# Gathers before the clearing, tokens before the weights: reordering the start of two stages of an attention and expert kernel

## The diff under test

In the expert stage, GpSimd issues the first four gathers before it clears `acc`, and no longer waits for the one-hot rows; VectorE waits for the cleared `acc` only at the first addition. The prefetch of the last layer's weights is issued after the first two gathers have landed. The table `sent` is made in four quarters, each before its quarter of `at_row`, and TensorE waits for a quarter at a time. TensorE transposes the first tile alone ahead of the first up product, and the second tile behind it.

In the last layer the first four token tiles get a PSUM bank each (before, they shared two), all four are split before any weight, and the three up matrices are split in pieces of two feature tiles (256 columns in each of the three row blocks) in the order in which the products need them. TensorE waits for one piece per matrix at each second feature tile.

```diff
--- before.py
+++ after.py
@@ -962,12 +962,14 @@
         def _(sp):
             for e in range(2):
                 load_expert(sp, e)
-            for dst, src in prefetch:
-                sp.dma_start(dst, src).then_inc(s["wl_in"], 16)
             sp.wait_ge(s["planned"], 1)
             for e in range(2):
                 sp.wait_ge(w_in[e], 32)
                 sp.sem_inc(s["expert_in"], 1)
+            for n in range(2):
+                sp.wait_ge(gathered[n], 16)
+            for dst, src in prefetch:
+                sp.dma_start(dst, src).then_inc(s["wl_in"], 16)
             for e in range(E - 2):
 
                 before = sp.value_load(plan[0:1, 2, e:e + 1], min_val=1, max_val=VISITS)
@@ -979,10 +981,10 @@
 
         @block.gpsimd
         def _(pool):
-            pool.wait_ge(s["rows_ok"], 4)
-            nc.gpsimd.memset(acc[:], 0.0).then_inc(s["acc_zero"], 1)
             pool.wait_ge(s["tokens_ok"], 1)
             for n in range(NT):
+                if n == NX:
+                    nc.gpsimd.memset(acc[:], 0.0).then_inc(s["acc_zero"], 1)
                 if n >= NX:
                     pool.wait_ge(s["xT_ok"], n - NX + 1)
                 pool.indirect_dma_start(out=xs[:, n % NX, :], out_offset=None, in_=y_dram,
@@ -1078,9 +1080,10 @@
             link(nc.vector.tensor_scalar(slot_a[:], slot_a[:], ROUND, ROUND, ALU.add, ALU.subtract))
             link(nc.vector.scalar_tensor_tensor(out=slot_b[:], in0=slot_a[:], scalar=-float(P), in1=slot_f[:], op0=ALU.mult, op1=ALU.add))
             link(nc.vector.tensor_tensor(in_col[:], cvec[:, 128:128 + NT].unsqueeze(1).broadcast_to([P, NT, NT]), over(slot_a[:], NT), ALU.is_equal))
-            nc.vector.tensor_tensor(sent[:], in_col[:].unsqueeze(2).broadcast_to([P, NT, 3, NT]), aux[:].unsqueeze(3).broadcast_to([P, NT, 3, NT]), ALU.mult).then_inc(s["sent_ok"], 1)
             for part in range(4):
                 own = slice(part * NT // 4, (part + 1) * NT // 4)
+                shape = [P, NT // 4, 3, NT]
+                nc.vector.tensor_tensor(sent[:, own], in_col[:, own].unsqueeze(2).broadcast_to(shape), aux[:, own].unsqueeze(3).broadcast_to(shape), ALU.mult).then_inc(s["sent_ok"], 1)
                 iota = cvec[:, 128:256].unsqueeze(1).broadcast_to([P, NT // 4, P])
                 nc.vector.tensor_tensor(at_row[:, own], iota, over(slot_b[:, own], P), ALU.is_equal).then_inc(s["rows_ok"], 1)
             dve.wait_ge(s["sorted_ok"], 1)
@@ -1103,7 +1106,6 @@
             nc.vector.tensor_copy(plan[:, 2, 0:E - 1], at_exp[:]).then_inc(s["planned"], 1)
             dve.wait_ge(s["saux_ok"], 1)
             dve.wait_ge(s["planned"], 1)
-            dve.wait_ge(s["acc_zero"], 1)
 
             def hidden_low(v):
                 p = v % 2
@@ -1129,6 +1131,8 @@
                                                in1=saux[:, 1, bass.ds(tile, 1)], op0=ALU.is_equal, op1=ALU.mult).then_inc(s["weigh_ok"], 1)
                 dve.wait_ge(s["down_ok"], v + 1)
                 dve.wait_ge(s["weigh_ok"], v + 1)
+                if isinstance(v, int) and v == 0:
+                    dve.wait_ge(s["acc_zero"], 1)
                 a = acc[:, bass.ds(tile * DM, DM)]
                 nc.vector.scalar_tensor_tensor(out=a, in0=banks[4 + v % 2][:, 0:DM], scalar=wm[:, 0:1], in1=a, op0=ALU.mult, op1=ALU.add).then_inc(s["added"], 1)
 
@@ -1153,9 +1157,9 @@
             nc.tensor.matmul(banks[1][:, 0:NT * E], cmat[:, 2, :], picks, start=True, stop=True).then_inc(s["ranked"], 1)
 
             fill(11)
-            pe.wait_ge(s["sent_ok"], 1)
             for n in range(NT):
                 if n % (NT // 4) == 0:
+                    pe.wait_ge(s["sent_ok"], n // (NT // 4) + 1)
                     pe.wait_ge(s["rows_ok"], n // (NT // 4) + 1)
                 ins = nc.tensor.matmul(banks[2][:, 0:3 * NT], at_row[:, n], sent[:, n].rearrange("p c n -> p (c n)"), start=(n == 0), stop=(n == NT - 1))
             ins.then_inc(s["sorted_ok"], 1)
@@ -1166,9 +1170,8 @@
                 ins.then_inc(s["xT_ok"], 1)
 
             fill(7)
-            for n in range(2):
-                pe.wait_ge(gathered[n], 16)
-                tile_in(n, 6 + n)
+            pe.wait_ge(gathered[0], 16)
+            tile_in(0, 6)
             pe.wait_ge(s["planned"], 1)
             pe.wait_ge(s["saux_ok"], 1)
 
@@ -1220,6 +1223,8 @@
                 ins.then_inc(s["down_ok"], 1)
 
             up(0, 0, None, 0)
+            pe.wait_ge(gathered[1], 16)
+            tile_in(1, 7)
             up(1, 1, 2, 2)
             down(0, 0)
             up(2, 0, 3, 3)
@@ -1266,9 +1271,18 @@
         out_st = [s["out_st0"], s["out_st1"]]
         ident = cmat[:, 0, :]
 
+        def piece(w, k):
+
+            if k >= 9:
+                part = slice((k - 9) * WC, (k - 8) * WC)
+                return w[3][:, part] if isinstance(w, list) else w[:, 3, part]
+            m, pair = k % 3, slice(k // 3 * 2 * P, (k // 3 + 1) * 2 * P)
+            whole = w[m][:] if isinstance(w, list) else w[:, m]
+            return whole.rearrange("p (c f) -> p c f", c=KD)[:, :, pair]
+
         def z_bank(n):
 
-            return 5 if n < GT and n % 2 else 6
+            return (6, 5, 4, 7)[n] if n < GT else 6
 
         block = ctx.enter_context(nc.Block())
 
@@ -1299,13 +1313,11 @@
                 nc.scalar.activation(zT[:, :, t * P:(t + 1) * P], banks[z_bank(n)][:, 0:DM].rearrange("p (c t) -> p c t", c=KD), ACT.Copy).then_inc(s["z_high"], 1)
 
             def w_high(k):
-                nc.scalar.activation(high[:, k // 3, k % 3 * WC:(k % 3 + 1) * WC], raws[k // 3][:, k % 3 * WC:(k % 3 + 1) * WC], ACT.Copy).then_inc(s["high_ok"], 1)
-
-            for k in range(3):
-                z_high(k)
-                w_high(k)
-            z_high(3)
-            for k in range(3, 12):
+                nc.scalar.activation(piece(high, k), piece(raws, k), ACT.Copy).then_inc(s["high_ok"], 1)
+
+            for n in range(GT):
+                z_high(n)
+            for k in range(12):
                 w_high(k)
             for g in range(NT // GT):
                 for j in range(KF2):
@@ -1331,9 +1343,8 @@
         def _(dve):
             def low_weights(k):
 
-                w, at = k // 3, k % 3 * WC
                 dve.wait_ge(s["high_ok"], k + 1)
-                nc.vector.tensor_tensor(low[:, w, at:at + WC], raws[w][:, at:at + WC], high[:, w, at:at + WC], ALU.subtract).then_inc(s["low_ok"], 1)
+                nc.vector.tensor_tensor(piece(low, k), piece(raws, k), piece(high, k), ALU.subtract).then_inc(s["low_ok"], 1)
 
             def low_tokens(n):
                 t = n % GT
@@ -1341,11 +1352,9 @@
                 hi = zT[:, :, t * P:(t + 1) * P]
                 nc.vector.tensor_tensor(zT_low[:, :, t * P:(t + 1) * P], banks[z_bank(n)][:, 0:DM].rearrange("p (c t) -> p c t", c=KD), hi, ALU.subtract).then_inc(s["z_low"], 1)
 
-            for k in range(3):
-                low_tokens(k)
-                low_weights(k)
-            low_tokens(3)
-            for k in range(3, 12):
+            for n in range(GT):
+                low_tokens(n)
+            for k in range(12):
                 low_weights(k)
             for g in range(NT // GT):
                 for j in range(KF2):
@@ -1366,9 +1375,8 @@
         @block.tensor
         def _(pe):
             def z_in(n):
-                before = n - 1 if n < GT else n
-                if before > 0:
-                    pe.wait_ge(s["z_low"], before)
+                if n >= GT:
+                    pe.wait_ge(s["z_low"], n)
                 for c in range(KD):
                     ins = nc.tensor.transpose(banks[z_bank(n)][:, c * P:(c + 1) * P], acc[:, n * DM + c * P:n * DM + (c + 1) * P], ident)
                 ins.then_inc(s["zT_ok"], 1)
@@ -1394,9 +1402,9 @@
                     for m in range(3):
                         if u >= 2:
                             pe.wait_ge(s[("m1_ok", "m2_ok", "m3_ok")[m]], u - 1)
-                        if g == 0 and j == 0:
-                            pe.wait_ge(s["high_ok"], 3 * (m + 1))
-                            pe.wait_ge(s["low_ok"], 3 * (m + 1))
+                        if g == 0 and j % 2 == 0:
+                            pe.wait_ge(s["high_ok"], j // 2 * 3 + m + 1)
+                            pe.wait_ge(s["low_ok"], j // 2 * 3 + m + 1)
                         if g and j == 1 and m == 0:
                             pe.wait_ge(s["z_out"], g * GT)
                         products(banks[m + 3 * (u % 2)][:],
```

## The computation

```python
# 1. a linear attention with a complex decay, a scan over 768 positions; 4 x 8 heads of 48
S = a * S + k_t (outer) v_t ;  y_t = q_t . Re(S)
x = y as 3072 tokens x 384
# 2. a mixture of 8 experts, each token goes to one of them
e_idx = argmax(x @ w_gate); gate_w = softmax(x @ w_gate)[e_idx]; eom = sigmoid(x @ w_output_gate)
for e in range(8):
    out[mask_e] = gate_w * eom[:, e] * (relu(x[mask_e] @ w1[e]) @ w2[e])   # 384 -> 1024 -> 384
# 3. the last layer
h = max(max(x @ w1, x @ w2), x @ w3)        # 384 -> 768
return h @ w_out                            # 768 -> 384
```

## Baseline

| what | value |
|---|---|
| median of three runs | 1138.6 us |
| the profiled execution: its own time, its span | 1138.86 us, 1137.1 us |
| TensorE matmul busy | 1019.0 us, 90% |
| VectorE, ScalarE, GpSimd busy | 643.4, 564.3, 212.1 us |
| first visit's 48 up matmuls (timeline, from 511.35 us) | 8.57 us |
| second visit's 48 up matmuls (timeline, from 520.29 us) | 5.62 us |
| granted TensorE clock, 501 to 507 us, 507 to 512 us, 512 to 520 us | 0.74, 0.50, 0.65 |
| granted TensorE clock, 818 to 825 us, 825 to 828 us, 828 to 834 us | 0.74, 0.50, 0.99 |
| transfers, 496 to 501 us, 501 to 507 us | 393 GB/s, 396 GB/s |

### Profiler output for the unedited kernel

How to read it: one execution, slowest core, us unless ns; L and a number is a source line. 1 busy time by engine, 2 the same in 40 slices (tenths; PEclk the granted TensorE clock), 3 DMA queues, 4 the chain that set the end, 5 groups by cost and what they waited for, 6 DMA issues and landing times. The chain is left out here.

```text
span 1137.1 us, 27372 instructions
## 1 busy us (share of the span) xinstructions
PE 1019.0 (90%) x10480; PEld 874.9 (77%) x10481; DVE 643.4 (57%) x1370; ACT 564.3 (50%) x910; POOL 212.1 (19%) x193
## 2 busy tenths in 40 slices
PE   5868877887788779769999999999899999999997
PEld 2556656566566657649999999999888888888886
DVE  5587877887788878754555665566641212121210
ACT  7677767776778676204445455544432121222221
POOL 2221212121213122040111110000012121222222
PEclk9677787878787868888999999999999999999999
DMA  9331434242524221190321312230000000000000
GB/s 186 73 75 41 99 64 85 51 99 52 111 54 83 47 48 42 56 387 27 133 96 57 132 46 107 97 112 0 1 1 29 1 28 1 29 7 22 14 15 28
DMA packets 172050, 74.86 MB, mean 66 GB/s; under 512 B 152864, under 2 KB 165280, under 8 KB 171936
## 3 DMA queue, kind: packets, MB, share of 16 engines
q1 hardware_dynamic: 165408, 59.15, 20.7%
q0 software_dynamic: 3072, 9.44, 2.4%
q10 hardware_dynamic: 3456, 4.72, 1.1%
HBM read 63.86 MB, written 9.44 MB: 64 GB/s over the span
## 5 line engine op out<-in xcount | busy, mean ns | idle before, releaser
L1198 PE MATMUL B<-xT,W 128*128 x1488 | 174.3, 278 | 1.4 <-ACT xT L1001 1.4
L1198 PEld LDWEIGHTS B<-xT,W 128*128 128x128 f32 x1488 | 172.0, 195 | 2.0 <-issue 2.0
L1121 DVE TENSOR_TENSOR W2l<-W,W2h 128x768 fp32r<-128x768 f32 x124 | 113.3, 955 | 38.1 <-ACT W2h L1021 37.4
L1383 PE MATMUL L<-zT,high 128*128 128x512 f32 x324 | 126.8, 391 | 1.8 <-DVE zT_low L1342 1.8
L1383 PE MATMUL L<-zT,low 128*128 128x512 f32 x324 | 126.6, 391 | 0.0
L1383 PE MATMUL L<-zT_low,high 128*128 128x512 f32 x324 | 126.6, 391 | 0.0
L1021 ACT ACTIVATE W2h<-W 128x768 fp32r x124 | 104.6, 846 | 34.3 <-PE B L1216 31.6
L303 POOL TENSOR_TENSOR qn<-qe,trig 128x384 f32<-128x384 f32 x48 | 64.9, 1351 | 246.5 <-ACT trig L375 232.5
L1285 POOL TENSOR_TENSOR h_low<-h_full,hz 128x512 fp32r<-128x512 f32 x36 | 46.5, 1290 | 315.9 <-ACT hz L1320 315.9
L1355 DVE TENSOR_TENSOR m<-L,m 128x512 f32<-128x512 f32 x36 | 24.9, 691 | 131.6 <-PE L L1383 131.6
L1320 ACT ACTIVATE hz<-h_full 128x512 fp32r<-128x512 f32 x36 | 22.8, 632 | 150.6 <-DVE h_full L1361 150.6
(11 more groups left out here) (179 smaller groups left out, 2051.8 us busy)
## 6 DMA issues: line engine op xcount, KB each, us to landing
W<-in_moe_w SPq DMA_DIRECT2D x16, 1536.0 KB, 10.2
are<-in_a_re SPq DMA_DIRECT2D x12, 384.0 KB, 3.9
aim<-in_a_im SPq DMA_DIRECT2D x12, 384.0 KB, 5.1
qin<-in_q SPq DMA_DIRECT2D x24, 192.0 KB, 3.0
kin<-in_k SPq DMA_DIRECT2D x24, 192.0 KB, 3.3
vin<-in_v SPq DMA_DIRECT2D x24, 192.0 KB, 3.2
vblk<-in_v SPq DMA_DIRECT2D x96, 48.0 KB, 2.4
attention_rows<-ysb ACTq DMA_DIRECT2D x24, 192.0 KB, 3.2
```

Of the source, the lines that this page charges most:

```text
L1121: nc.vector.tensor_tensor(W2l[:, g], w2raw[:, bass.ds(base + g * GC, GC)], W2h[:, g], ALU.subtract).then_inc(s["w2_low_ok"], 1)
L1198: ins = nc.tensor.matmul(banks[2 * p + half][:, j % 4 * P:(j % 4 + 1) * P], W1[:, w, c * FF + j * P:c * FF + (j + 1) * P], xf[:, bass.ds(x ...
L1383: ins = nc.tensor.matmul(out_, stationary(a_, c), moving(b_, c), start=(c == 0 and k == 0), stop=(c == count - 1 and k == 2))
```

## Expected

TensorE was taken to bound the touched stages, so its waits removed come off the end: 1138.6 - 8.8 (routing) - 1.7 (last layer) = 1128.1 us; predicted 1128 us, range 1124.5 to 1131.5.

## On the chip

Change in run time: -0.9%.

The changed kernel took 1128.6 us (median of four runs, 1126.19 to 1131.28) and the kernel before, in the same runs, 1140.13 us (1137.99 to 1141.91). The ratio is 0.991, with a 95% interval of 0.9888 to 0.9932, so 7.8 to 12.8 us less. In the profiled executions the span fell from 1137.1 to 1129.5 us.

A forecast was written before the change was run, and what follows sets the result against it.

The forecast's parts named there:

- The clearing first, then the gather: Routing: GpSimd clears the accumulator until 501.48 us before the gather; with clearing behind four gathers, a gather starts at about 496.5.
- The gather lands in 3.1 us instead of 6: Routing: with the prefetch behind two gathers, the gather lands in some 3.1 us, the least seen, so near 500 us.
- The first product 8.3 us sooner: Routing: plan, now the later one, ready near 501.2 us; first product starts near 503 instead of 511.35.
- the quarters of the sorting tables: Routing: entries coming in quarters start the sorting about 0.5 us earlier, so the plan is ready near 501.2 us.
- The clock gives 1.8 us and the gap between the products takes 1.3: First product: shorter wait holds the clock for most of it, 1.8 us gained; second tile's transposes and copy wait add 1.3.
- The last layer 1.7 us less: Last layer's head: four token tiles through near 822.3 us, one weight piece follows, first product near 823.5 instead of 825.13.
- The way to the other side: Strongest counter-case: gathers still land in 6 us, half clock through two whole visits (9.9 us more each), about 1141 us.

## Afterwards

### Why the prediction was right

The forecast was 1128 us with a range of 1124.5 to 1131.5, and the kernel took 1128.6 us against 1140.13 before.

**The main cause of the gain.** TensorE's wait for the first sorted tile was made of two delays in a row, and the change removed both. GpSimd cleared the accumulator for 7.8 us before it issued the first gather, and that gather then shared the transfer engines with 4.7 MB of weights that are needed 300 us later. From the token list to the first up product it took 14.58 us before and 7.36 after. With the clearing alone put back it took 11.50 us, with the prefetch alone put back at its early place 10.22 us, so 4.1 and 2.9 us more. In the trace the gather started 3.8 us sooner behind the list and its tile was on TensorE 2.9 us sooner behind that start; 1.3 us more came from not waiting for the second tile, and 0.7 us was lost again because the plan (the table of visits that VectorE makes) is now the last wait. The second, small part is the last layer's head, 1.75 us. In the timed runs the kernel with the clearing put back had a ratio of 0.9959 to the kernel before, that with the prefetch put back 0.9939, that with the last layer's change alone 0.9982, and the whole change 0.991. The intervals of the second and the last of these overlap (0.992 to 0.9958, 0.9888 to 0.9932), so what the prefetch costs is shown by the distances in the trace and not by the times.

**The clearing first, then the gather: right, with nearly the same size.** It was read from GpSimd's row that the gather waits not for the token list but for the clearing. The first gather's start moved from 4.9 us behind the list to 1.1 us. The forecast had it start as soon as the list was there, which was some 0.9 us too early. That cost nothing, since even so the tile was there 0.7 us before the plan.

**The gather lands in 3.1 us instead of 6: right.** The least time among later gathers, taken as that over free queues, gave 3.1; it was 3.3 from the gather's start to TensorE's transposes, and 6.8 with the prefetch early. The Trainium skill says on its page "DMA: Bandwidth & Descriptors", section "Queues, rings and completion order", that each engine takes turns between its queues a packet at a time. The trace agrees as far as it goes: at 387 GB/s of loads the gather took 3.5 us longer, and did not have to wait for the rest of the 4.7 MB, some 12 us at that rate.

**The first product 8.3 us sooner: 7.3 in the trace.** Two pieces of this term were mis-sized. The plan is indeed the last wait now, but from its end to the first product it takes 2.3 us, not 1.8. The rows of before held that size: there the product started 2.25 us behind the start of the last transposes (509.10 to 511.35 us). And the quarters of the sorting tables were to bring the list, and with it the plan, 0.5 us sooner; in the profiled execution it was 0.1, while in the profiles of four other kernels with the same quarters the list came 0.7 to 1.0 us sooner. The fillers (products that nothing reads, which keep TensorE busy) in front of the sorting had taken 8.1 us in that execution instead of some 7.4; the granted clock stood at 0.58 of full speed there between 484 and 487 us, and at 1.00 in the kernel before. What set the sorting's start, at 11.9 us from the routing's start, is the end of the fillers, and not the first quarter, ready at 10.5. Cutting the fillers from eleven to seven started the sorting at 10.6 us, and the clock was at half for nearly the whole of it, so the list came at 20.9 us. The quarters were not put back alone, so their own share is not shown.

**The clock gives 1.8 us and the gap between the products takes 1.3: 1.3 and 1.2 in the trace.** The two came out even, where the forecast had 0.5 us left over. The first product took 7.25 instead of 8.57 us, and the second started 8.86 us behind the first, 8.94 before. The clock fell 1.4 us into the first product and was at half for some 3.4 of its 7.25 us (granted at 1.00 until 507 us, 0.50 to 509, 0.65 to 511, then 1.00), so it held for little more than half of it. The gain did not follow the length of the wait, which was the reason given: with the clearing put back TensorE stood still for 4.6 us before the first tile, and the product took 7.24 us all the same. The first tile alone ahead of the product was no part of the gain: with two tiles ahead, as before the change, the first product started 0.8 us later, and the first down product came 21.10 us behind the list instead of 21.5 to 21.6.

**The last layer 1.7 us less: right.** The first product came 1.95 us sooner behind the first transpose and the layer was 1.75 us shorter. It takes the pieces by pairs of feature tiles: with the old thirds of a matrix, all else changed, the product came at 5.79 us instead of 4.06, and at 6.01 before. Once tokens come first the weights are the last wait, and three pieces of one matrix cost two more VectorE steps of 0.88 us than one piece.

**The sum.** By the trace it is 9.2 us less and by the prediction 10.5, against 7.8 to 12.8 in the timed runs. The timed runs can't tell 9.2 from 10.5, and the closeness of 1128 to 1128.6 is in part luck, since the forecast started from 1138.6 and the kernel before took 1140.13 with the later run counted. The way to the other side (gathers that still take 6 us, and half clock through two whole visits, about 1141 us) did not happen: the first gather did not land late, and half clock covered only part of the first product. It was also added up wrongly. With 3 us for the gathers and 9.9 us for each of two visits on top of 1128.1 it comes to about 1151 us; 1141 has one visit at half clock.

### What to carry to other kernels

At a stage's start list everything that an engine or a queue does before the first useful operand, and ask of each item who needs it and when: here a clearing needed over 20 us later and a load needed 300 us later stood in front of the one transfer on which all else waited. When a first wait is shortened, look at which operand becomes the last one; putting the tokens first brought the first product only 0.2 us until the weights came in the order of their use, and 1.95 us with it. Work that fills TensorE's idle time is to be judged by the clock of what follows it, and not by its own time.

### What the runs showed of the hardware

The granted clock of TensorE took two ways behind one and the same wait. At the last layer's head, with the same instructions and the same 2.56 us of idle time, it fell behind the wait in four executions (the changed kernel, that with two tiles ahead of the first product, that with fewer fillers, and the last layer's change alone) and stayed at full speed in two (the prefetch early, the clearing first). In three of the four the first product behind the wait was slow already; with the last layer's change alone five products ran at full speed and the clock fell then. First the changed kernel, in the view of stretches (the tokens of a line as above: us, busy us of PE, PEld, DVE, ACT, POOL, granted clock, transfers):

```profile
814.90:817.40 2.50, 0.00 (x0) 0.00 (x0) 2.50 (x6) 2.50 (x5) 0.00 (x0) 1.00 0.00 0
817.40:819.00 1.60, 1.56 (x4) 1.30 (x5) 1.60 (x3) 1.60 (x3) 0.00 (x0) 0.57 0.00 0
819.00:821.00 2.00, 2.00 (x6) 1.51 (x6) 2.00 (x4) 2.00 (x4) 0.00 (x0) 0.50 0.04 8
```

The same view of the kernel with the prefetch issued early:

```profile
813.40:815.90 2.50, 0.00 (x1) 0.00 (x0) 2.50 (x6) 2.50 (x5) 0.00 (x0) 1.00 0.00 0
815.90:817.50 1.60, 1.54 (x7) 1.31 (x8) 1.60 (x3) 1.60 (x3) 0.00 (x0) 1.00 0.00 0
```

Four matmuls run in 1.6 us in the first and seven in the second. The layer took 315.95 to 316.27 us in the four executions with the fall and 314.45 and 314.60 in the two without, so the fall costs about 1.6 us, nearly as much as this part of the change brings (1.75 us, and there the clock fell before as well as after). The Trainium skill says on its page "TensorE: Matmul & The Clock Gate", section "Part 1: The HAM clock gate (the "warmup" mystery)", that the number of slow matmuls differs between runs of one kernel, and advises not to fit to one. The trace agrees: eight slow products in one execution and none in the other. A single profile can therefore not tell differences below about 1.6 us at this place.

A shorter wait can cost more than a longer one: 1.9 us of idle time in front of the sorting, with seven fillers instead of eleven, were followed by more than 13 us at half clock (490 to some 503.8 us) in which TensorE was busy without a pause, while the clock stayed up in two of the six executions with 2.56 us at the last layer's head. What decides this is not settled here.
